# Chunked delta-rule kernel: odd heads swap the halves of a chunk (eight array tiles instead of four), and a key gram moves

**Profile.** How to read it: one execution, slowest core, us unless ns; L and a number is a source line. 1 busy time by engine, 2 the same in 40 slices (tenths; PEclk the granted TensorE clock), 3 DMA queues, 4 the chain that set the end, 5 groups by cost and what they waited for, 6 DMA issues and landing times.

```text
span 694.1 us, 22162 instructions
## 1 busy us (share of the span) xinstructions
PE 678.7 (98%) x9476; PEld 606.3 (87%) x9476; DVE 440.0 (63%) x659; ACT 392.1 (56%) x650; POOL 213.0 (31%) x224
## 2 busy tenths in 40 slices
PE   6999999999999999999999999999899999999997
PEld 4657899999999999999999888888689999999997
DVE  5969747775793793884112444433587777777772
ACT  4673356357348446543445444443587777777772
POOL 2694312341452351343223100000144333333320
PEclk9999999999999999999999999999999999999999
DMA  8981322432341432341015856600334544444421
GB/s 291 388 266 51 125 85 78 151 106 80 108 131 57 120 117 61 116 154 48 34 48 190 259 179 179 195 8 1 60 73 84 85 94 91 94 89 89 84 54 47
DMA packets 87192, 79.28 MB, mean 114 GB/s; under 512 B 50048, under 2 KB 73728, under 8 KB 87104
## 3 DMA queue, kind: packets, MB, share of 16 engines
q1 hardware_dynamic: 84432, 74.73, 39.0%
q10 hardware_dynamic: 2672, 3.24, 1.3%
HBM read 47.55 MB, written 18.87 MB: 96 GB/s over the span
## 4 chain that ended last, share of the span: by engine, by line
PE 94%; DMA 2%; issue 1%; DVE 1%; ACT 1%; SPq 0%; DVEq 0%; ACTq 0%
PE ps L1694 32%; PE ps L614 14%; PE ps L654 14%; PE ps L629 13%; PE ps L1708 5%; PE ps L1648 3%; PE ps L1619 3%; PE ps L1570 2%; DMA kt<-in_w3t 2%; PE ps L1601 2%; PE ps L1561 2%; PE ps L1661 2%; PE ps L1631 1%; PE ps L1675 1%; ACT e L392 0%
## 5 line engine op out<-in xcount | busy, mean ns | idle before, releaser
L1091 POOL TENSOR_TENSOR msb<-asb 128x256 f32<-128x256 f32 x88 | 76.0, 866 | 202.6 <-ACT asb L1469 197.8
L1469 ACT COPY asb<-ps 128x512 f32<-128x512 f32 x96 | 55.9, 586 | 114.0 <-PE ps L1694 113.5
L336 POOL COPY mrest<-mfirst 128x1024 uint16<-128x1024 uint16 x22 | 42.7, 1943 | 206.4 <-DVE mfirst L527 206.4
L392 ACT ACTIVATE e<-ps,stats 128x1024 f32<-128x1024 f32 x24 | 26.8, 1116 | 52.3 <-DVE stats L513 48.5
L614 PE MATMUL ps<-mh,w34h 128*128 128x512 f32 x144 | 56.0, 389 | 0.0
L614 PE MATMUL ps<-ml,w34h 128*128 128x512 f32 x144 | 56.0, 389 | 0.0
L614 PE MATMUL ps<-mh,w34l 128*128 128x512 f32 x144 | 56.0, 389 | 0.0
L1694 PE MATMUL ps<-xh,w1h 128*128 128x256 f32 x288 | 55.8, 302 | 0.0
L1694 PE MATMUL ps<-xh,w2h 128*128 128x256 f32 x288 | 52.2, 290 | 0.0
L1694 PE MATMUL ps<-xl,w2h 128*128 128x256 f32 x288 | 50.1, 283 | 0.0
L1694 PE MATMUL ps<-xh,w2l 128*128 128x256 f32 x288 | 50.0, 282 | 0.0
(11 more groups left out here) (184 smaller groups left out, 1663.5 us busy)
## 6 DMA issues: line engine op xcount, KB each, us to landing
m_dram<-msb SPq DMA_DIRECT2D x42, 256.0 KB, 2.4
mrest<-m_dram SPq DMA_DIRECT2D x36, 256.0 KB, 5.8
kt<-in_keys SPq DMA_DIRECT2D x12, 512.0 KB, 4.5
vs<-in_vtok SPq DMA_DIRECT2D x12, 384.0 KB, 3.7
ks<-in_ktok SPq DMA_DIRECT2D x12, 384.0 KB, 4.5
out<-wst SPq DMA_DIRECT2D x48, 96.0 KB, 2.2
z<-in_queries SPq DMA_DIRECT2D x12, 256.0 KB, 4.2
mfirst<-m_dram SPq DMA_DIRECT2D x12, 256.0 KB, 5.5
```

The costliest lines, as they stand in the source:

```text
L336: pool.tensor_copy(planes[:, s, 0, :], ubuf16[:, s, :, 0]).then_inc(l_split, 1)
L392: act.activation(e[:, :], hb[s], ACT.Exp, bias=nmax[:, s:s + 1], accum_out=es[:, s:s + 1]).then_inc(expd, 1)
L1091: pool.tensor_tensor(stage(half, f)[:, f % 2, :], asb[:, f % 2, 0:HT], asb[:, f % 2, HT:2 * HT], ALU.mult).then_inc(product, 1)
L1469: act.copy(asb[:, f % 2, :], abbank[f % 2]).then_inc(a_kept, 1)
```

**Starting point.**

- time, median of 3 runs: 698.61 us (697.51 to 699.99)
- the profiled execution: 695.86 us, span 694.1 us
- PE busy: 678.7 us, 98%
- PEld (weight loads, overlapping PE): 606.3 us, 87%
- VectorE (DVE) / ScalarE (ACT) / GpSimd (POOL) busy: 440.0 / 392.1 / 213.0 us
- chain that ended last: PE 94%, DMA 2%, issue 1%, DVE 1%, ACT 1%
- of it on the lines of the change: L1619 (inverse) 3%, L1631 (cross) 1%, L1561 (key grams) 2%
- granted TensorE clock, mean: 0.998

**Reference program.**

```python
def attention(q, k, v, beta):                  # (4, 8, 768, 48) each, beta (4, 8, 768)
    k_n = k / (np.linalg.norm(k, axis=-1, keepdims=True) + 1e-06)
    state = np.zeros((B, H, D, D))
    for t in range(S):
        kt, vt, bt = k_n[:, :, t], v[:, :, t], beta[:, :, t, None]
        y[:, :, t] = np.einsum('bhd,bhde->bhe', q[:, :, t], state)
        v_old = np.einsum('bhde,bhd->bhe', state, kt)
        state = state + bt[:, :, :, None] * np.einsum('bhd,bhe->bhde', kt, vt - v_old)
    return y

x = attention(q, k, v, beta).transpose(0, 2, 1, 3).reshape(3072, 384)
x = ((x @ w1) * (x @ w2)) @ w3 @ w_out          # 384 -> 1024 -> 1024 -> 384
h = x @ w_in                                    # 384 -> 1024
s = h * softmax(h)
out = layernorm(s) * g_ln @ wo2                 # 1024 -> 384
```

**Patch.** In odd heads the two halves of a chunk swap places in the partitions, so that the inverse and cross products of odd heads use four other 32x32 tiles of the array than those of even heads: eight in all. The place of a half is now `half ^ g ^ (h & 1)`. With it go the order of tokens in the inputs (`placed`), the masks of the query grams (the mask alternates from head to head; VectorE and GpSimd run as many instructions as before), and the corners: ScalarE now copies those of even and odd heads apart, eight copies of 32x128 instead of four of 32x256 for each half of a group. The very first copy of the unknowns is split in the same way, eight copies of 32x192 instead of four of 32x384. Apart from that, the second key gram of the next group (in four of the six groups, in their first half) moves behind half an `up` unit, nine matmuls, and so stands directly ahead of the second inverse product.

```diff
--- before.py
+++ after.py
@@ -861,6 +861,9 @@
         def hc(h):
             return slice(h * D, (h + 1) * D)
 
+        def heads(view):
+            return view.rearrange("p (h e) -> p h e", e=D)
+
         def state_rows(bb):
             return slice(64 * (1 - bb), 64 * (1 - bb) + D)
 
@@ -877,15 +880,23 @@
             at = 64 * (bb ^ g)
             return slice(at, at + C)
 
-        def half_rows(bb, g, half):
-
-            at = 64 * bb + HB * (half ^ g)
+        def place_of(g, half, h):
+
+            return half ^ g ^ (h & 1)
+
+        def half_rows(bb, g, half, h):
+
+            at = 64 * bb + HB * place_of(g, half, h)
             return slice(at, at + HB)
 
-        def c_half_rows(bb, g, half):
-
-            at = 64 * (bb ^ g) + HB * (half ^ g)
+        def c_half_rows(bb, g, half, h):
+
+            at = 64 * (bb ^ g) + HB * place_of(g, half, h)
             return slice(at, at + HB)
+
+        def columns_at(place):
+
+            return slice(HB * place, HB * (place + 1))
 
         def diagonal(tt, banks, half, place):
 
@@ -1067,8 +1078,11 @@
                 for bb in range(2):
                     pool.sem_inc(pool_passed, 1)
                     p = z[u_rows(bb), 0, bb, tile, :, :]
-                    pool.tensor_tensor(p, p, mask[u_rows(bb), tile % NP, :].unsqueeze(1).to_broadcast([C, H, C]),
-                                       ALU.mult).then_inc(pt_first, 1)
+                    g = tile % NP
+                    m = mask[u_rows(bb), g, :]
+                    alternate = bass.AP(m.tensor, m.offset, [list(m.ap[0]), [0, H // 2], [C * (1 - 2 * g), 2], [1, C]])
+                    p = p.rearrange("p (k o) c -> p k o c", o=2)
+                    pool.tensor_tensor(p, p, alternate, ALU.mult).then_inc(pt_first, 1)
                     pool.wait_ge(pt_first, 2 * tile + bb + 1)
 
             def low_w(j):
@@ -1145,8 +1159,10 @@
                 g = tile % NP
                 for bb in range(2):
                     c = c_rows(bb, g)
-                    ins = dve.tensor_tensor(z[u_rows(bb), par, bb, tile, :, :], bank[c],
-                                            mask[c, g, :].unsqueeze(1).to_broadcast([C, H, C]), ALU.mult)
+                    m = mask[c, g, :]
+                    alternate = bass.AP(m.tensor, m.offset, [list(m.ap[0]), [0, H // 2], [C * (1 - 2 * g), 2], [1, C]])
+                    ins = dve.tensor_tensor(z[u_rows(bb), par, bb, tile, :, :].rearrange("p (k o) c -> p k o c", o=2),
+                                            bank[c].rearrange("p (k o) c -> p k o c", o=2), alternate, ALU.mult)
                 ins.then_inc(pt_made, 1)
 
             def first_diagonals(tt):
@@ -1408,8 +1424,10 @@
                     act.wait_ge(gd_first, tt + 1)
                 for g in range(NP):
                     for bb in range(2):
-                        ins = act.copy(a21[half_rows(bb, g, 0), n % 2, tt, :, :],
-                                       banks[c_half_rows(bb, g, 0), g, :, HB * (1 - g):HB * (2 - g)])
+                        for odd in range(2):
+                            ins = act.copy(a21[half_rows(bb, g, 0, odd), n % 2, tt, odd::2, :],
+                                           banks[c_half_rows(bb, g, 0, odd), g, odd::2,
+                                                 columns_at(place_of(g, 1, odd))])
                 ins.then_inc(gram_kept, NP)
 
             def keep_u(q, half, done, kept):
@@ -1419,8 +1437,10 @@
                     act.wait_ge(w_low, 2 * NP)
                     for g in range(NP):
                         for bb in range(2):
-                            rows = half_rows(bb, g, half)
-                            ins = act.copy(us[rows, g, bb, :], chain[g][rows, :])
+                            for odd in range(2):
+                                rows = half_rows(bb, g, half, odd)
+                                ins = act.copy(heads(us[rows, g, bb, :])[:, odd::2, :],
+                                               heads(chain[g][rows, :])[:, odd::2, :])
                 else:
                     for bb in range(2):
                         ins = act.copy(us[u_rows(bb), :, bb, :], both[u_rows(bb)])
@@ -1615,7 +1635,7 @@
                 for h in range(H):
                     for bb in range(2):
                         for g in range(NP):
-                            r, to = c_half_rows(bb, g, half), half_rows(bb, g, half)
+                            r, to = c_half_rows(bb, g, half, h), half_rows(bb, g, half, h)
                             ins = pe.matmul(chain[g][to, hc(h)], ti[r, par, (NP * tt + g) * H + h, :],
                                             right[g][r, hc(h)], start=True, stop=True,
                                             tile_position=(r.start, to.start))
@@ -1627,7 +1647,7 @@
                 for h in range(H):
                     for bb in range(2):
                         for g in range(NP):
-                            r, below = half_rows(bb, g, 0), c_half_rows(bb, g, 1)
+                            r, below = half_rows(bb, g, 0, h), c_half_rows(bb, g, 1, h)
                             ins = pe.matmul(chain[g][below, hc(h)], a21[r, par, tt, h, :],
                                             us[r, g, bb, hc(h)], start=True, stop=True,
                                             tile_position=(r.start, below.start))
@@ -1745,9 +1765,9 @@
                     fill(tt, 1, 1)
                     cross_half(n, par, tt)
                     fill(tt, 2)
+                    fill(tt, 3, 0)
                     if early:
                         next_key_grams(n, 1)
-                    fill(tt, 3, 0)
                     apply_inverse(n, par, tt, 1, rhs2, u2_done)
                     fill(tt, 3, 1)
                     fill(tt, 4)
@@ -1796,8 +1816,10 @@
         return a.reshape(NP, 2, H, NG, 2, 2, HB, -1)
 
     def placed(a):
-        a = split(a)
-        return np.stack([a[0], a[1][:, :, :, :, ::-1]])
+        a = split(a).copy()
+        for g in range(NP):
+            a[g][:, 1 - g::2] = a[g][:, 1 - g::2, :, :, ::-1].copy()
+        return a
 
     def tokens(a):
         return a.transpose(3, 1, 5, 6, 4, 0, 2, 7).reshape(NG, P, -1)
```

**Predicted.** TensorE, 94% of the chain of waits, was taken as the bound: -7 + 6.4 + 0.8 + 0.5 = +0.7 us, with changeovers and closer starts together -1, giving 697.5 us, range 692 to 705.

**Outcome.** The edit cost 1.1% of the run time.

The changed kernel takes 706.6 us (median of 4 runs, 705.34 to 707.55) against 698.76 us (median of 4 runs of the kernel before). The ratio is 1.0111, 95% interval 1.0085 to 1.0137: it is slower by 1.1%, or 7.8 us. The profiled execution has a span of 705.5 us.

What follows compares the result with a forecast made beforehand.

Steps and rivals of the forecast that it cites:

- the gram is delayed by 1.1 us: First half of four groups: nine matmuls put ahead of the second key gram take 1.27 us; 1.1 us of delay counted.
- The chain behind it: ScalarE in four halves: copy of u, in order behind the corner copies, has almost no slack; outputs start 1.6 us late.
- 36 bursts lose 0.2 us each: TensorE's 24 inverse and 12 cross bursts: eight tiles save 63 x 3.3 = 0.2 us each, about 7 us in all.
- the third burst's gain: In the four halves where outputs start late, this gain (4 x 0.2 us) disappears in the wait: +0.8 us.
- The likeness with the bursts of 64-wide tiles: The states burst starts a matmul every 15 ns, 30 ns for a pair; eight tiles might bring the round to about 30 ns.
- The round: Inverse and cross bursts before the change: four array tiles take turns, so each gets a matmul every 43 ns.
- the way in which the bursts gain nothing: Issue keeps burst starts at 10.8 ns; only the late outputs and 0.5 us remain: 705.5 us. No separate chance given.
- a delay of 6.4 us: Outputs in the first half of four groups start 1.1 + 0.6 - 0.1 = 1.6 us late, four times.
- Corner copies: ScalarE, each corner copy split in two: four take 1.49 us, eight of half the size perhaps 2.1 us.
- The extra copies of the first group: ScalarE's additional copies in the first group cost perhaps 0.5 us.
- starts closer than 7.5 ns: Some chance that matmul starts within the bursts come closer than 7.5 ns, weighed with about -1.4 us.
- a changeover less: One changeover of the TensorE array saved, less about 0.1 us per group.

**Why the prediction was wrong.**

The prediction was 697.5 us, 692 to 705, faster the likeliest. Measured were 706.6 us, 7.8 us slower. Two steps failed: the delay of the gram left out the wait for a bank (2.06 us measured for 1.1 us), and the gain per burst was set too high (0.08 us measured for 0.2 us).

**Main cause of the outcome.** The second key gram was moved behind half an `up` unit. That half unit writes into a bank which ScalarE must first empty, and in ScalarE's program order this copy stands behind the diagonals and corners of the first gram. The gram needed no such bank and had covered the time. In the trace TensorE waits 0.86 to 0.89 us for it, and the gram starts 2.06 us later than before. ScalarE idles 2.54 us for the gram (1.08 us before), so the next unit's bank is late as well (0.58 to 1.08 us of waiting). In the four halves the outputs start 1.95 to 2.43 us late. The move alone, on the kernel before, makes it 0.8% slower (ratio 1.0079); the change with only the gram put back is as fast as before (1.0005); and the full change with only ScalarE's two bank copies put ahead of the corners and second diagonals is so too (1.0001). With four tiles and the gram moved, the same new order of ScalarE brings 1.0079 (1.0053 to 1.0105) down to 1.0024 (0.9992 to 1.0057). So the order of ScalarE is most of the cost of the move, and the later gram by itself, as far as the noise allows to say, the rest.

**The step "the gram is delayed by 1.1 us" failed.** The prediction counted the nine matmuls put ahead of the gram and took for granted that they could run at once. Measured: the gram comes 2.06 us later, counted from the states burst, and nearly 0.9 us of that is the wait for the bank, a term that the prediction put at nothing. In the kernel before, the bank copy ran from 271.18 to 271.77 us and the place of the moved unit was 271.6 us: even with the old, shorter corner copies it would have had to wait (with the move alone the outputs were 1.44 us late). The chain behind it was read rightly: gram, diagonals, corners, root, copy of the unknowns, outputs, with hardly any slack. The prediction had the outputs 1.6 us late; it was 2.43 us. The 2.43 us, read where the kernel before had no pause of its own, are already shortened by two faster bursts (0.16 us), so 2.6 us stand against the predicted 1.6 us: four times 1.0 us, 4.0 us of the miss.

**The step "36 bursts lose 0.2 us each" was mis-sized.** A burst, the small products of one inverse or cross step, went from 0.88 to 0.80 us. All 36 gain 2.9 us for the predicted 7 us. Less the third burst's gain in four halves, which the wait swallows, that is 2.9 - 0.3 = 2.6 us for the predicted 7 - 0.8 = 6.2 us: 3.6 us of the miss. The likeness with the bursts of 64-wide tiles, 30 ns for a round, didn't hold. The round was also misread: a burst of 64 records is 32 products, two records each, so a tile comes back after four products, which is eight records or 86 ns, and not after 43 ns. The starts went from 10.8 to (0.80 - 0.20) / 63 = 9.5 ns. With half of the columns in every product a burst takes 0.74 us, with half of the stationary columns 0.77 us, and no order of the 32 products is below 0.80 us, while putting each tile back after four products gives 0.86 us. Reuse of a tile was worth 0.06 us; the rest of the pace, some 9 ns, hardly falls when columns are halved, so it goes with the number of pairs of weight load and product (by exclusion; nothing else was varied). The prediction named this only as the way in which the bursts gain nothing; the truth lay between. The 705.5 us that it gave for that way come close to 706.6 us by luck: they had no gain of the bursts (2.6 us was real) and a delay of 6.4 us (9.6 us was real, counted without the bursts' gain). The Trainium skill, "TensorE: Matmul & The Clock Gate", Part 3 on packing small matmuls, gives about 4 ns as the cost of a further tile; here the rows show 9.5 ns per load and product, and the measurement decides.

**The steps that held.** Corner copies: predicted 2.1 us for eight, measured 2.14 us. The third burst's gain is lost in the wait in four halves: with ScalarE setting the start of the outputs there, yes. A half without the move gained 0.24 us, three bursts of 0.08 us (26.26 us for 26.50 us). The extra copies of the first group were on the list, at half their size: 0.5 us were predicted; the first copy of the unknowns took 2.56 us for 1.91 us and TensorE waited 0.99 us for it.

**What was added without a row.** The predicted sum was +0.7 us, and 1.8 us was taken off for starts closer than 7.5 ns and for a changeover less, the larger part with no row behind it. In all: 3.6 us too much gain, 4.0 us too little delay, 1.8 us taken off and 0.5 us too little for the first group, together 9.9 us; the miss was 7.8 + 1.1 = 8.9 us. Most of the difference is in the delay. The kernel before had short pauses of its own in two of the four halves, so that the outputs there came 1.95 and 2.18 us later, not 2.43 us. The four delays add up to 9.0 us, and the four halves grew by 8.95 us. Without the gain of their eight bursts that is a delay of 9.6 us, 3.2 us more than the predicted 6.4 us, and the sum of the misses is 9.1 us.

**What the doubled copies did.** They aren't innocent: with eight tiles and the gram in its old place the outputs are 0.60 us late, and the bursts' gain is spent (ratio 1.0005). With three copies for eight it shows: the outputs come 0.24 us earlier than before, and the ratio is 0.9972 (0.9941 to 1.0003) with the first group left alone, and 0.996 (0.9934 to 0.9986) when the first copy of the unknowns is done in two pieces as well. Four tiles with the three copies are as fast as before (0.9991). Corner copies cut in two without the new tiles cost nothing (0.9996), but those took 1.70 us, not 2.14 us.

**What to carry to other kernels.**

Before a piece of filler is moved ahead of a step, ask what the filler itself waits for: a buffer that another engine frees in program order may be behind exactly the work that the filler was to hide. Read the slack of that second engine at each place where the first one takes something from it, not only at the end of its chain. And a faster burst on the bounding engine is worth nothing in those stretches that another engine's queue ends; shorten that queue first (here three wide copies of rows partly unused, for eight narrow ones), and then the 0.08 us per burst reach the end of the chain.

**What the runs showed of the hardware that was not expected.**

Eight ScalarE copies of 32x128 from PSUM take 1.70 us when two in a row use the same partitions and 2.14 us when each changes them, though each single copy is recorded with about 0.26 us. A copy on the same partitions starts about 0.16 us after the one before it and overlaps it; a copy on others starts about 0.27 us after, when that one has ended. One copy of 128x256 and two of 64x256 take 1.13 us together.

The first 60 us differ between the profiled executions. Each kernel has one trace, so it is not shown whether the kernel or the execution makes the difference; two kernels with the same instructions there differ by 5.7 us (61.77 us before the change, 67.51 us with only the gram moved). In most of the profiled executions the first cross burst stops ahead of its last 13 instructions, and no engine's result is named as what it waited for ("issue"). It stopped 0.78 us before the change, 2.41 us after, 5.08 us in the kernel with only the gram moved, and not at all in the fastest kernel. Behind the longer stops the granted TensorE clock falls. The windows of the kernel with only the gram moved, around its stop of 5.08 us (stretch: us, PE busy, granted clock, DMA share, GB/s):

```profile
44.00:50.00 6.00, 1.99 (x55) 0.95 0.97 214
50.00:56.00 6.00, 4.93 (x82) 0.50 0.06 22
```

TensorE was busy 1.99 of 6 us, and then worked at half of full speed, the lower of its two levels, through the next 6 us. In the kernel before the same stretch (6.00 us busy) has a clock of 1.00; in the changed kernel, behind its 2.41 us, 0.72. The next inverse burst took 1.50 us instead of 0.88 us. So an idle stretch there costs more than its own length. What stops the burst at that place stayed open; only intervals behind it were compared above.
